# Experts' second product: one matmul of 464 columns for two of 232

## The diff under test

`hid_hi` and `hid_lo` of a block now lie side by side in one tile `hid` (for the experts 232 + 232 columns). The matmuls `hi x hid_hi` and `hi x hid_lo` become one of 464 columns, whose two halves land side by side in the bank; `lo x hid_hi` adds to the first half. A block of outputs thus takes two matmuls where it took three. When the outputs are split, VectorE makes two operations per bank: `y_rest` = first half - `x_hi`, and `x_lo` = `y_rest` + second half; a bank's second operation comes after the next bank's first. The dense layer's matmuls are as before.

```diff
-        hid_hi, hid_lo = ([nc.alloc_sbuf_tensor_at(f"{n}{r}", [P, BR], F32R, offset=x_rows_at + (k * NH + r) * BR * 4)
-                           for r in range(NH)] for k, n in enumerate(("hid_hi", "hid_lo")))
+        hid = [nc.alloc_sbuf_tensor_at(f"hid{r}", [P, 2 * BR], F32R, offset=x_rows_at + 2 * r * BR * 4)
+               for r in range(NH)]
+        hid_hi, hid_lo = ([x[:, k * BR:(k + 1) * BR] for x in hid] for k in range(2))
+
+        both_hi, both_lo = ([x[:, k * EN:(k + 1) * EN] for x in hid] for k in range(2))
+        y_rest = [nc.alloc_sbuf_tensor_at(f"y_rest{c}", [P, EN], F32, offset=x_rows_at + (2 * c * BR + 2 * EN) * 4)[:, :]
+                  for c in range(KC)]
...
             def output_lo(e):
                 at = dve.value_load(offsets[0:1, bass.ds(e, 1)], min_val=0, max_val=NT * P)
+
+                def second_terms(c):
+                    dve.wait_ge(rest_ready, e * KC + c + 1)
+                    dve.tensor_tensor(x_lo[:, bass.ds(at + c * XW, EN)], y_rest[c],
+                                      y_bank[c][:, EN:2 * EN], ALU.add).then_inc(y_lo_ready, 1)
+
                 for c in range(KC):
                     dve.wait_ge(y_hi_ready, e * KC + c + 1)
-                    dve.tensor_tensor(x_lo[:, bass.ds(at + c * XW, EN)], y_bank[c][:, 0:EN],
-                                      x_hi[:, bass.ds(at + c * XW, EN)].bitcast(F32), ALU.subtract)\
-                        .then_inc(y_lo_ready, 1)
+                    dve.tensor_tensor(y_rest[c], y_bank[c][:, 0:EN], x_hi[:, bass.ds(at + c * XW, EN)].bitcast(F32),
+                                      ALU.subtract).then_inc(rest_ready, 1)
+                    if c >= 1:
+                        second_terms(c - 1)
+                second_terms(KC - 1)
...
                     hi, lo = (x[w][:, 2 + f // 4, o:o + P] for x in (w_hi, w_lo))
-                    h_hi, h_lo = (x[f % NH][:, 0:EN] for x in (hid_hi, hid_lo))
-                    bank_ = y_bank[c][:, 0:EN]
-                    pe.matmul(bank_, hi, h_hi, start=(f == 0), stop=False)
-                    pe.matmul(bank_, lo, h_hi, start=False, stop=False)
-                    last = pe.matmul(bank_, hi, h_lo, start=False, stop=(f == FE - 1))
+
+                    low = lambda: pe.matmul(y_bank[c][:, 0:EN], lo, both_hi[f % NH], start=False, stop=False,
+                                            skip_group_check=True)
+                    if f > 0:
+                        low()
+                    last = pe.matmul(y_bank[c][:, 0:2 * EN], hi, hid[f % NH][:, 0:2 * EN], start=(f == 0),
+                                     stop=(f == FE - 1), skip_group_check=True)
+                    if f == 0:
+                        low()
```

More of the change, by code:

```diff
@@ L263, in build_program @@
         y_done = sem("y_done")
+        rest_ready = sem("rest_ready")
         y_hi_ready = sem("y_hi_ready")
@@ L673, in expert @@
                     act.wait_ge(hidden_done, e * FE + f + 1)
-                    act.activation(hid_hi[f % NH][:, 0:EN], hidden_bank[f % NH][:, 0:EN], ACT.Relu)\
+                    act.activation(both_hi[f % NH], hidden_bank[f % NH][:, 0:EN], ACT.Relu)\
                         .then_inc(hid_hi_ready, 1)
@@ L961, in expert @@
                     dve.wait_ge(hid_hi_ready, e * FE + f + 1)
-                    dve.scalar_tensor_tensor(out=hid_lo[f % NH][:, 0:EN], in0=hidden_bank[f % NH][:, 0:EN],
-                                             scalar=0.0, in1=hid_hi[f % NH][:, 0:EN].bitcast(F32),
+                    dve.scalar_tensor_tensor(out=both_lo[f % NH], in0=hidden_bank[f % NH][:, 0:EN],
+                                             scalar=0.0, in1=both_hi[f % NH].bitcast(F32),
                                              op0=ALU.max, op1=ALU.subtract).then_inc(hid_lo_ready, 1)
```

## What the kernel has to compute

```python
h = np.maximum(np.einsum('ecd,edf->ecf', disp, w1), 0.0)
y = np.einsum('ecf,efd->ecd', h, w2)
...
out[i] = gate_w[i] * y[expert_idx[i], pos[i]]
```

## Baseline

| | before |
|---|---|
| time, median of 3 runs | 442.28 us |
| profiled execution: its own time | 444.22 us |
| profiled execution: span | 442.3 us |
| TensorE matmuls, busy | 419.2 us (95% of the span), 3242 instructions |
| VectorE busy | 253.9 us (57%), 462 instructions |
| ScalarE busy | 208.8 us (47%), 396 instructions |
| TensorE granted clock, from 105 us on | 1.00 of full speed |
| chain that ended last | TensorE 87%, VectorE 4%, DMA 3%, issue 3% |

### Its profile

How to read it: one execution, slowest core, us unless ns; L and a number is a source line. 1 busy time by engine, 2 the same in 40 slices (tenths; PEclk the granted TensorE clock), 3 DMA queues, 4 the chain that set the end, 5 groups by cost and what they waited for, 6 DMA issues and landing times.

```text
span 442.3 us, 8285 instructions
## 1 busy us (share of the span) xinstructions
PE 419.2 (95%) x3242; PEld 405.7 (92%) x3242; DVE 253.9 (57%) x462; ACT 208.8 (47%) x396; POOL 62.5 (14%) x76
## 2 busy tenths in 40 slices
PE   1899879999999999999999999999999999999995
PEld 1788778779999999999999999999999999999994
DVE  7999988847766766767873663243332433243331
ACT  1256656426575565565753643343334333343331
POOL 8222214720000000000005600110002000020002
PEclk9999989679999999999999999999999999999998
DMA  8999982764855855855677000010001000010001
GB/s 168 268 267 282 308 266 59 258 239 133 271 186 169 273 181 183 265 174 202 229 225 263 0 2 0 9 46 1 0 2 53 2 0 1 0 55 0 1 0 56
DMA packets 37956, 56.38 MB, mean 127 GB/s; under 512 B 4800, under 2 KB 27840, under 8 KB 37920
## 3 DMA queue, kind: packets, MB, share of 16 engines
q1 hardware_dynamic: 35872, 50.95, 37.8%
q0 software_dynamic: 1920, 4.73, 2.7%
q10 hardware_dynamic: 128, 0.20, 0.2%
HBM read 44.06 MB, written 11.81 MB: 126 GB/s over the span
## 4 chain that ended last, share of the span: by engine, by line
PE 87%; DVE 4%; DMA 3%; issue 3%; ACT 1%; POOL 1%; SPq 1%; DVEq 0%; POOLq 0%; ACTq 0%
PE bank L1224 12%; PE bank L1222 12%; PE bank L1223 12%; PE bank L1365 7%; PE bank L1363 7%; PE bank L1364 7%; PE bank L1243 5%; PE bank L1245 5%; PE bank L1244 5%; PE bank L1105 2%; PE bank L1124 2%; DMA raw<-w 2%; PE bank L1093 2%; PE bank L1054 1%; DVE bwd L760 1%
## 5 line engine op out<-in xcount | busy, mean ns | idle before, releaser
L1032 DVE SCALAR_TENSOR_TENSOR arena<-arena,bank 128x384 f32<-128x384 f32 x64 | 35.4, 552 | 82.8 <-ACT arena L729 82.8
L865 DVE TENSOR_TENSOR w_lo<-raw,w_hi 128x1536 fp32r<-128x1536 f32 x40 | 70.2, 1757 | 22.1 <-ACT w_hi L654 22.0
L729 ACT ACTIVATE arena<-bank,bias 128x384 f32<-128x384 f32 x64 | 37.0, 578 | 66.7 <-PE bank L1224 66.6
L1223 PE MATMUL bank<-x_lo,w_hi 128*128 128x384 f32 x192 | 65.1, 339 | 0.0
L1222 PE MATMUL bank<-x_hi,w_hi 128*128 128x384 f32 x192 | 64.6, 336 | 0.5 <-issue 0.5
L1364 PE MATMUL bank<-w_lo,hid_hi 128*128 128x384 f32 x192 | 64.8, 337 | 0.0
L1224 PE MATMUL bank<-x_hi,w_lo 128*128 128x384 f32 x192 | 64.7, 337 | 0.0
L1365 PE MATMUL bank<-w_hi,hid_lo 128*128 128x384 f32 x192 | 64.7, 337 | 0.0
L1363 PE MATMUL bank<-w_hi,hid_hi 128*128 128x384 f32 x192 | 64.6, 337 | 0.0
L1036 DVE SCALAR_TENSOR_TENSOR hid_lo<-arena,hid_hi 128x384 fp32r<-128x384 f32 x64 | 35.8, 559 | 37.9 <-ACT hid_hi L732 37.9
L1222 PE MATMUL bank<-xt_hi,w_hi 128*128 128x232 f32 x192 | 54.4, 283 | 0.1
(11 more groups left out here) (138 smaller groups left out, 760.4 us busy)
## 6 DMA issues: line engine op xcount, KB each, us to landing
raw<-w SPq DMA_DIRECT2D x32, 768.0 KB, 4.8
arena<-qk SPq DMA_DIRECT2D x22, 192.0 KB, 4.9
slots_x<-arena SPq DMA_DIRECT2D x8, 384.0 KB, 5.8
arena<-slots_x SPq DMA_DIRECT2D x8, 384.0 KB, 4.9
raw<-w_in SPq DMA_DIRECT2D x4, 768.0 KB, 4.2
raw<-w_out SPq DMA_DIRECT2D x4, 768.0 KB, 5.5
arena<-alpha SPq DMA_DIRECT2D x24, 96.0 KB, 4.2
arena<-v SPq DMA_DIRECT2D x12, 192.0 KB, 5.7
```

The source lines that it names most:

```text
L729: act.activation(shifted[f % 2], hidden_bank[f % NH][:, 0:BR], ACT.Relu, bias=bias3[:, 0:1]).then_inc(shift_ready, 1)
L865: dve.tensor_tensor(w_lo[w][:, n, :], raw[:, n, :], w_hi[w][:, n, :].bitcast(F32), ALU.subtract)\
L1223: pe.matmul(bank_, hi, lo_in, start=False, stop=False)
```

## A guess before measuring

TensorE was taken to set the pace in the expert stage, with VectorE and ScalarE working behind it. The sum was 442.3 - 3.0 + 6.4 + 0.6 = 446.3 us, with a range of 443.9 to 448.3 us.

## Timing with the edit

Change in run time: +1.4%.

| | before | after |
|---|---|---|
| time, median of 4 runs | 442.68 us (441.91 to 444.91) | 448.9 us (446.72 to 451.98) |
| ratio after / before | | 1.0136, 95% interval 1.0097 to 1.0174 |
| profiled execution: its own time | 444.22 us | 448.51 us |
| profiled execution: span | 442.3 us | 446.5 us |
| TensorE matmuls | 3242 | 3050 (192 fewer) |

The kernel became slower: by 6.0 us by the ratio (4.3 to 7.7 us), by 4.2 us from span to span of the two traces.

What follows compares the result with a forecast made beforehand.

Steps and rivals of the forecast that it cites:

- The gain: TensorE's expert outputs: one 464-column matmul replaces two of 232, saving 0.016 us for each of 192 pairs, about 3.0 us.
- The wait: At each of seven expert changes, TensorE waits for the previous expert's x_lo: 0.92 us more each, 6.4 us in all.
- The entry to the dense layer: At the entry to the last stage only block 0's wait counts, adding another 0.6 us.
- The other side: Early VectorE chain stages have more slack, the wait grows only 0.2 us per change: 441.0 us; no separate chance given.
- the base of the sum: Time of the whole kernel before the change, taken as 442.3 us, to which gain and waits were added.

## Review

### Why the prediction was wrong in size and right in mechanism

**The main cause.** The change gives back about 3 us on TensorE and adds 0.9 us of waiting at each change of expert. TensorE may begin the next expert's outputs in a bank only when VectorE has finished the last `x_lo` operation on it. That took one operation per bank and takes two, and the six of an expert follow each other on VectorE, so the first bank is free after the third operation instead of the first. With the added VectorE operation alone, and three narrow matmuls, the kernel took 450.6 us, 1.62% more (7.2 us). With the wide matmul alone it took 440.3 us, 0.69% less (3.1 us). Together they make +4.1 us; the change, timed beside those two, cost 3.6 us (1.9 to 5.3).

**The gain: joining two matmuls saves 0.016 us, in 192 pairs about 3.0 us.** Held. The trace of the changed kernel has 0.320 us for two matmuls where three took 0.335, so 0.015 us a pair and 2.9 us in all. The forecast took it from two sizes that the kernel before already ran, 232 columns in 0.1117 us and 384 in 0.1744 us: what no column explains is paid once per matmul. Whether it belongs to the matmul or to the weight load that goes with each (both fell from 3242 to 3050), no run separates. The Trainium skill ("TensorE: Matmul & The Clock Gate", section "Back-to-back issue gap") gives N / 2.4 + 2.5 ns as the gap of an isolated matmul at full clock, and for a stream with weight loads about 81 ns at 128 columns and about 131 ns at 512. By the formula, as an estimate, 232 columns would take 99 ns, and a pair joined would save 2.5 ns, 0.5 us in all. The traces of this case have 112 ns for 232 columns, 208 ns for 464 and 15 ns saved, and they decide.

**The wait: about 0.62 us for the first output bank of an expert, some 0.30 us for the second, nothing for the third, 0.92 us a change.** Held. In the trace TensorE waits 0.61 us for the first bank, and the first matmul of the second is 0.19 us late. Behind each of these two matmuls its successor starts a further 0.10 us late; the kernel before had one such gap, of 0.08 us. Together that is 0.61 + 0.19 + 0.20 - 0.08 = 0.92 us. An expert became 0.56 us longer, where 0.92 less 0.37 of gain, 0.55 us, had been forecast. With the added operation alone it became 0.88 us longer.

VectorE kept its step of 0.31 us although each bank's second operation waits on a semaphore of the first, two or three places ahead of it. The Trainium skill ("VectorE: DVE Perf Modes", section "The DRAIN you can't avoid") tells of eight copies that took the same time with a semaphore after each as with one after the last, and that the semaphore costs nothing extra there. The trace agrees for the waits it has: the six operations followed each other at 0.31 us, as the three of before did. What other orders would cost no run shows. If a bank's second operation came right behind its first, the first bank would be free after two operations instead of three, 0.31 us earlier, as far as VectorE could keep its step then.

**The entry to the dense layer: another 0.6 us.** Held: the idle time there went from 0.47 to 1.11 us.

**The other side: the hand-over has more slack than the row of the kernel before shows.** It was not there. Before, `x_lo` of the first bank ended at 153.74 us and TensorE began at 153.83 us, just as its turn came. Even these 0.09 us were mostly no slack: after, the first bank's last operation ended at 155.85 us and TensorE began at 155.91 us, so some 0.06 us pass between the two in any case. The operation came 0.62 us later in its row than before (it ended 1.01 us after VectorE's first began instead of 0.39), and 0.61 us of that arrived on TensorE.

**The step that failed: the base of the sum, 442.3 us, to which 4.0 us were added for 446.3 us, with a range up to 448.3 us.** The difference of 4.0 us was right to the traces. From the first output split to the last they differ by 3.8 us and at the entry to the dense layer by 0.6 us, and the first expert, which has the gain without a wait, gives 0.4 us back: 4.0 us. That the whole spans differ by much the same, 4.2 us, is in part luck, as they also differ where the change does nothing. The base was not right: 442.3 us was the median of three runs that lay within 1.2 us. The profiled execution's own time, 444.22 us, stood outside them already. Over 20 runs the kernel before has a median of 443.3 us (440.9 to 446.4), 1.0 us above the base. The change has over 11 runs one of 448.2 us (445.2 to 452.0). The first four of them had the 448.9 us that were to be forecast, 0.7 us more; seven further runs had 448.1 us. That leaves some 0.9 us of the miss of 2.6 us: 5.0 us lie between the two medians instead of 4.0. Whether they are a cost of the change is not shown: the first four runs give 4.3 to 7.7 us, just above the forecast 4.0 us, and the seven further ones 1.9 to 5.3 us, with it inside. The runs of one kernel spread over some 5 us, and the range left 2 us upward for base, gain and wait together.

Where the scatter comes from stays open. Six traces differ by 2.7 us at the first output split, before any added wait; both the earliest and the latest had a granted clock of 1.00 from 87 to 99 us, so that clock alone does not explain it. The run of 452.0 us left no trace.

### What to carry to other kernels

Ask of every operation that a faster engine hands to a slower one whether it lies ahead of a buffer's release, and read the slack of that release between starts before pricing the work: here 24 operations on an engine that was 57% busy cost 7 us, since the first bank was given back 0.09 us before it was used, of which some 0.06 us were no slack. Joining two matmuls that share weights saves the fixed part of one (0.015 us here), so it pays in a long row, and here 24 pairs an expert (0.37 us) lost to a hand-over that grew by 0.92 us. Three runs close together are a poor base for a forecast of 1%: give the base its own share of the range.

### What the runs showed of the hardware

The cost of a matmul on float32 halves was linear from 232 to 464 columns: 0.1117, 0.1744 and 0.320 - 0.1117 = 0.208 us at the full granted clock, 0.41 to 0.42 ns a column and about 0.015 us that each pays. VectorE's operations on 232 columns, each 0.39 us long in the records, started every 0.31 us when six stood in a row, three of them with a wait on one that stood two or three places ahead. The first matmul into a bank that VectorE had given back was followed by a gap of about 0.1 us: its successor started 0.28 to 0.33 us later instead of 0.21 us for 464 columns, and 0.19 to 0.21 us later instead of 0.11 us for 232. It needs no visible wait: in the kernel before that matmul itself started 0.11 us after its predecessor, on time, and its successor 0.19 us later. What makes the gap is not shown.
